# Two stages in one program: the attention's last chain interleaved with the first layer's entry, and the second half of the sequence produced backward

**Profile.** How to read it: one execution, slowest core, us unless ns; L and a number is a source line. 1 busy time by engine, 2 the same in 40 slices (tenths; PEclk the granted TensorE clock), 3 DMA queues, 4 the chain that set the end, 5 groups by cost and what they waited for, 6 DMA issues and landing times.

```text
span 1129.1 us, 23952 instructions
## 1 busy us (share of the span) xinstructions
PE 1077.2 (95%) x10258; PEld 1026.1 (91%) x10258; DVE 546.2 (48%) x1082; ACT 398.6 (35%) x758; POOL 178.9 (16%) x225
## 2 busy tenths in 40 slices
PE   4899999999999849999999999999999999999998
PEld 3698888889889839999999999999999999999998
DVE  6777777777776235242222234265333435424221
ACT  2667666666676214231111112133212212211211
POOL 6343344444443100000000000000000000000000
PEclk9899999999999768999999999999999999999999
DMA  5122122222211143311002000021010010000001
GB/s 120 35 49 45 35 48 49 49 50 49 49 45 65 66 125 109 98 43 43 1 1 70 2 1 1 1 84 57 8 36 21 1 39 25 2 22 22 21 22 42
DMA packets 86544, 46.50 MB, mean 41 GB/s; under 512 B 53492, under 2 KB 84776, under 8 KB 86440
## 3 DMA queue, kind: packets, MB, share of 16 engines
q1 hardware_dynamic: 86440, 44.98, 14.3%
HBM read 35.53 MB, written 11.85 MB: 42 GB/s over the span
## 4 chain that ended last, share of the span: by engine, by line
PE 62%; DVE 1%; DMA 1%; SPq 0%; ACT 0%; issue 0%; DVEq 0%
PE dn L1392 9%; PE up L1394 9%; PE dn L1394 9%; PE up L1392 9%; PE dn L1393 9%; PE up L1393 9%; PE sd L1392 2%; PE sd L1393 2%; PE sd L1394 2%; PE sd L1449 1%; PE sd L1436 1%; DMA stage<-moe_V 0%; DMA stage<-moe_w_ch 0%; PE sd L1442 0%; DVE work L1308 0%; PE sd L1461 0%
## 5 line engine op out<-in xcount | busy, mean ns | idle before, releaser
L1296 DVE SCALAR_TENSOR_TENSOR hid_l<-up,hid_h 128x384 fp32r<-128x384 f32 x192 | 107.1, 558 | 377.2 <-ACT hid_h L1243 377.1
L1243 ACT ACTIVATE hid_h<-up 128x384 fp32r<-128x384 f32 x192 | 94.3, 491 | 504.1 <-PE up L1394 504.1
L1392 PE MATMUL dn<-w2h,hid_h 128*128 128x384 f32 x576 | 198.7, 345 | 0.4
L1392 PE MATMUL up<-act_h,w1h 128*128 128x384 f32 x576 | 194.2, 337 | 1.2 <-DVE act_l L1312 1.2
L1394 PE MATMUL up<-act_h,w1l 128*128 128x384 f32 x576 | 194.9, 338 | 0.0
L1393 PE MATMUL up<-act_l,w1h 128*128 128x384 f32 x576 | 194.1, 337 | 0.0
L1393 PE MATMUL dn<-w2l,hid_h 128*128 128x384 f32 x576 | 193.8, 337 | 0.0
L1394 PE MATMUL dn<-w2h,hid_l 128*128 128x384 f32 x576 | 193.7, 336 | 0.0
L401 DVE CAST_PREDICATED zi<-merge_mask,zb 128x512 f16<-128x512 uint8 x144 | 99.1, 696 | 25.7 <-PE zb L678 24.5
L1392 PEld LDWEIGHTS up<-act_h,w1h 128*128 128x128 f32 x576 | 108.8, 189 | 2.0 <-DVE act_l L1312 1.6
L1392 PEld LDWEIGHTS dn<-w2h,hid_h 128*128 128x128 f32 x576 | 108.1, 188 | 2.2 <-issue 1.6
(11 more groups left out here) (150 smaller groups left out, 1658.6 us busy)
## 6 DMA issues: line engine op xcount, KB each, us to landing
stage<-moe_w_ch SPq DMA_DIRECT2D x24, 384.0 KB, 3.8
kq_t<-q_t SPq DMA_DIRECT2D x24, 256.0 KB, 3.5
k_raw<-k SPq DMA_DIRECT2D x24, 192.0 KB, 3.4
v_in<-v SPq DMA_DIRECT2D x24, 192.0 KB, 3.2
x_rows<-x_sb SPq DMA_DIRECT2D x6, 384.0 KB
work<-x_sb SPq DMA_DIRECT2D x4, 576.0 KB, 3.9
work<-x_mem SPq DMA_DIRECT2D x4, 576.0 KB, 5.2
y_mem<-x_sb SPq DMA_DIRECT2D x12, 192.0 KB, 6.9
```

Source lines behind the costliest of these rows:

```text
L1243: nc.scalar.activation(hid_h[:, f % 2], up_b[f % 2][:, 0:HALF], ACT.Relu).then_inc(s_hh, 1)
L1296: nc.vector.scalar_tensor_tensor(hid_l[:, f % 2], up_b[f % 2][:, 0:HALF], 0.0, hid_h[:, f % 2], ALU.max, ALU.subtract).then_inc(s_hl, 1)
L1392: nc.tensor.matmul(bank, ah, bh, start=start, stop=False)
```

**Timings so far.**

- Median of 3 runs: 1131.04 us (1130.59 to 1131.32)
- The profiled execution's own time: 1130.91 us
- Its span, first to last instruction: 1129.1 us
- Mean granted clock of PE: 0.974
- PE busy: 1077.2 us, 95%
- DVE, ACT, POOL busy: 546.2, 398.6, 178.9 us

**Computes.**

```python
# attention: delta rule with a state of 48 x 48 per image and head
for t in range(S):
    y[t] = q[t] @ state
    state = state + beta[t] * outer(k_n[t], v[t] - k_n[t] @ state)
# layer 1: low rank mixing along the sequence, then an MLP
u = x + (x.T @ U @ V).T
x = u + relu(u @ w_ch1) @ w_ch2
# layer 2: real part of a 2D Fourier transform, a norm, then an MLP
u = x + real(fft(fft(x, axis=1), axis=2))
out = u + relu(norm(u) @ w2_ch1) @ w2_ch2
```

**Modification.**

- `attention` and `mlps` become one function `network` with one block. Semaphores of the layers get names `m_...`. Attention tensors that are needed only until slot 10 are laid out so that the layers' tensors may overlap them.
- The chain of pair 11 (slot 11) and `START` plus the first `step` are written in one hand order per engine. The entry uses six PSUM banks of the attention in rotation. `update` and `new_state`, and the gated keys behind them, are left out for pairs 10 and 11; in these two slots the output is added to x by DVE instead of copied by ACT.
- SP issues U, V and the first weight chunk once slot 9's last transposes and predicated copies are done. DVE makes three copies of U in slot 10, waiting for their loads.
- Queries of chunks 3 to 5 are read in backward order, and their Gram products get a second mask, so that outputs of chunk c land in tile 8 - c already mirrored. Position 384 needs a product of its own: `middle`, in slots 6 and 7, four products per image with one query column as the weights, and a copy of one row by ACT.
- `mirror_x`, `x_rows`, `x_mem`, `load_x`, POOL's copy back, and the second load of the identity are gone; the low rank reads and writes `x_sb` itself. U is still mirrored by SP.
- At the start POOL clears one tile of x (128 x 1536 values), the Gram mask's load grows from 128 to 256 KB, and one small load is added. The rest of the layers is the same text under new names.

```diff
+    backward = (j < C - i).astype(np.float32)
+    gram_mask = np.stack([np.concatenate([-strict, m], 1) for m in (strict, backward)], 1)
...
+def tile_of(c):
+    return c if c < NC // 2 else NC + NC // 2 - 1 - c
+def query_order():
+    forward = np.arange(HALF).reshape(-1, C)
+    backward = C * np.arange(NC // 2 + 1, NC + 1)[:, None] - np.arange(C)[None, :]
+    return np.concatenate([forward, backward]).reshape(-1)
...
-def mirror_x(sp, mem, x_sb, n):
-    x_rows, x_mem, s_spill = mem["x_rows"], mem["x_mem"], mem["s_spill"]
-    c, par, half = n // 2, n % 2, S // 2
-    cols = slice(2 * par * DM, 2 * par * DM + 2 * DM)
-    at = (c + NC // 2) * B * DM
-    sp.dma_start(x_rows[C * c:C * c + C, cols], x_sb[:, at + cols.start:at + cols.stop]).then_inc(s_spill, 16)
-    sp.wait_ge(s_spill, 16 * (U_MOVES + sum(X_MOVES[:n]) + 1))
-    first = 1 if c == 0 else 0
-    last = C * c + C - 1
-    if c == 0:
-        sp.dma_start(x_mem[0:1, cols], x_rows[0:1, cols]).then_inc(s_spill, 16)
...
+    up_b, dn_b, sd_b = zb, [xb[0], xb[1], pb[0]], [pb[1], cb[0], cb[1]]
+    start_b = [pb[1], xb[0], xb[1], pb[0], zb[0], zb[1]]
...
+            for g in range(2):
+                sp.wait_ge(s_nt[g], NPAIR)
+                sp.wait_ge(s_first[g], NPAIR)
+                sp.wait_ge(s_kt[g], NPAIR)
+            sp.wait_ge(s_kb, NPAIR - 2)
+            sp.wait_ge(side["s_spill"], 32)
+            sp.dma_start(u4[:, 0:HT, 0], side["U"][0:HALF].rearrange("(t p) r -> p t r", p=C)).then_inc(m_u, 16)
+            sp.dma_start(u4[:, HT:ST, 0], side["u_mem"].rearrange("(t p) r -> p t r", p=C)).then_inc(m_u, 16)
+            load(("V",))
+            load(("w", 0, 0))
+            load(("w", 0, 1))
+            for c in range(2, N_CHUNKS):
+                load(("w", 0, c))
+            for i in range(5):
...
+                def low_rank_copies():
+                    if s != NPAIR - 2:
+                        return
+                    dve.wait_ge(m_u, 32)
+                    for n in range(1, 4):
+                        last = nc.vector.tensor_copy(u4[:, :, n], u4[:, :, 0])
+                    last.then_inc(m_ready, 1)
...
+                if s == NPAIR - 1:
+                    right(1)
+                    right(0)
+                    staging(("V",))
+                    side_work(("g", 0))
+                    staging(("w", 0, 0))
+                    side_work(("h", 0, 0))
+                    side_work(("h", 0, 1))
+                    side_work(("h", 0, 2))
+                    side_work(("h", 0, 3))
+                    side_work(("h", 0, 4))
+                    residual(1)
+                    side_work(("h", 0, 5))
+                    staging(("w", 0, 1))
+                    residual(0)
+                    side_work(("turn", 0, 0, 0))
+                    side_work(("turn", 0, 0, 1))
+                    solution(1)
+                    side_work(("turn", 0, 0, 2))
+                    solution(0)
+                    output(1)
+                    step(0, 0, 0)
+                    output(0)
+                    return
...
+                def output(g):
+                    if not chain or it < NC - 1:
+                        return
+                    if s == NPAIR - 2:
+                        dve.wait_ge(s_mid_out[g], 2)
+                    x = x_part_of(x_sb, it, 2 * par + g)
+                    nc.vector.tensor_tensor(x, product(5, g), x, ALU.add).then_inc(s_y[g], 1)
                 def new_state(g):
                     if not chain:
+                        return
+                    if it == NC - 1:
+                        output(g)
                         return
                     dve.wait_ge(s_c[g], 6 * s + 6)
                     for o in range(2):
...
+                if what[0] == "V":
+                    for g in range(2):
+                        act.wait_ge(s_y[g], NPAIR - 1)
+                    v4 = buffer_of(what)
+                    nc.scalar.copy(vs[:, 0:HALF + 1], v4[:, 0:HALF + 1])
+                    nc.scalar.copy(vs[:, HALF + 1:S], v4[:, S - 1:HALF:-1]).then_inc(m_whi, 1)
+                    return
+                if what == ("table", 0):
...
+                def middle(g):
+                    if it != NC // 2:
+                        return
+                    act.wait_ge(s_blank, 1)
+                    act.wait_ge(s_mid[g], par + 1)
+                    nc.scalar.copy(x_part_of(x_sb, NC - 1, 2 * par + g)[0:1],
+                                   pb[g][0:1].rearrange("p (h d) -> p h d", h=H)[:, :, 0:D]).then_inc(s_mid_out[g], 1)
...
+                if s == NPAIR - 1:
+                    high(1, 0)
+                    high(0, 0)
+                    staging(("V",))
+                    staging(("w", 0, 0))
+                    side_work(("g", 0))
+                    solved(1)
+                    solved(0)
+                    staging(("w", 0, 1))
+                    high(1, 1)
+                    high(0, 1)
+                    side_work(("turn", 0, 0, 0))
+                    side_work(("turn", 0, 0, 1))
+                    side_work(("turn", 0, 0, 2))
+                    step(0, 0, 0)
+                    return
...
+                if USE[item] in (len(START), len(START) + 1):
+                    pe.wait_ge(s_y[USE[item] - len(START)], NPAIR)
+                if kind == "g":
+                    if n == 0:
+                        pe.wait_ge(m_ready, 1)
+                    pe.wait_ge(s_y[n % 2], NPAIR - 1 + n // 2)
...
+                def middle(g):
+                    if it != NC // 2:
+                        return
+                    pe.wait_ge(s_q_row, 16)
+                    pe.wait_ge(s_state[g], s - 1)
+                    pe.wait_ge(s_first_t[g], pp)
+                    pe.wait_ge(s_ntc[g], pp)
+                    for p in range(HP):
+                        last = nc.tensor.matmul(
+                            pb[g][0:1, C * p:C * p + C].rearrange("p (o d) -> p o d", d=DP)[:, :, 0:D],
+                            q_row[:, 2 * par + g, p:p + 1], state[par][:, g, p], start=True, stop=True)
+                    last.then_inc(s_mid[g], 1)
                 def update(g):
-                    if not chain:
+                    if not chain or it == NC - 1:
                         return
                     pe.wait_ge(s_y[g], s + 1)
...
+                if s == NPAIR - 1:
+                    old_values(1)
+                    old_values(0)
+                    side_work(("g", 0))
+                    solve(1, 0)
+                    solve(0, 0)
+                    side_work(("h", 0, 0))
+                    side_work(("h", 0, 1))
+                    side_work(("h", 0, 2))
+                    side_work(("h", 0, 3))
+                    side_work(("h", 0, 4))
+                    side_work(("h", 0, 5))
+                    check_back(1, 0)
+                    check_back(1, 1)
+                    check_back(0, 0)
+                    check_back(0, 1)
+                    side_work(("turn", 0, 0, 0))
+                    side_work(("turn", 0, 0, 1))
+                    side_work(("turn", 0, 0, 2))
+                    solve(1, 1)
+                    output(1, 0)
+                    output(1, 1)
+                    solve(0, 1)
+                    step(0, 0, 0)
+                    output(0, 0)
+                    output(0, 1)
+                    return
                 old_values(1)
```

More of the change, by code:

```diff
@@ L974, in sem, with two @@
     def sem(name):
-        return ctx.enter_context(nc.semaphore("m_" + name))
+        return ctx.enter_context(nc.semaphore(name))
+    def two(name):
+        return [sem(f"{name}{g}") for g in range(2)]
+    INITS = 7
+    NQ = 3
     NB = 3
@@ L995, in mlps @@
+    sb("level", [C, 22], F32)
+    u4 = sb("u4", [C, ST, 4, RANK], F32)
+    stage = sb("stage", [C, 2, SW], F32)
     low_rank = sb("low_rank", [C, 2, 4 * EW], F32R)
@@ new lines, in network @@
+    s_init = sem("s_init")
+    s_pads = sem("s_pads")
+    s_beta_ps = sem("s_beta_ps")
+    s_beta = sem("s_beta")
+    s_k = sem("s_k")
+    s_q = [sem(f"s_q{n}") for n in range(NQ)]
+    s_q_row = sem("s_q_row")
+    s_v = two("s_v")
+    s_sq = sem("s_sq")
+    s_ss = sem("s_ss")
+    s_sqrt = sem("s_sqrt")
+    s_eps = sem("s_eps")
+    s_rn = sem("s_rn")
+    s_kn = sem("s_kn")
+    s_bnow = sem("s_bnow")
+    s_kb = sem("s_kb")
+    s_kt = two("s_kt")
+    s_kev = two("s_kev")
+    s_gr = two("s_gr")
@@ new lines, in network @@
+    s_ge = sem("s_ge")
+    s_nh = two("s_nh")
+    s_nt = two("s_nt")
+    s_ntc = two("s_ntc")
+    s_first = two("s_first")
+    s_first_t = two("s_first_t")
+    s_keep = two("s_keep")
+    s_keep_t = two("s_keep_t")
+    s_z = two("s_z")
+    s_mg = two("s_mg")
+    s_x = two("s_x")
+    s_xev = two("s_xev")
+    s_c = two("s_c")
+    s_r = two("s_r")
+    s_rhi = two("s_rhi")
+    s_rlo = two("s_rlo")
+    s_x0 = two("s_x0")
+    s_rx = two("s_rx")
+    s_res = two("s_res")
+    s_w = two("s_w")
@@ new lines, in network @@
+    m_ready = sem("m_ready")
```

(41 more changed lines are left out.)

1694 lines of the change are left out of this document (794 added, 900 removed).

**After the run.** New time over old: 0.9734, so faster.

| | before | after |
|---|---|---|
| median | 1131.17 us (4 runs, 1130.59 to 1131.32) | 1101.11 us (4 runs, 1098.05 to 1103.28) |
| ratio | | 0.9734, 95% interval 0.9712 to 0.9756 |
| profiled execution / its span | 1130.9 / 1129.1 us | 1103.11 / 1101.3 us |
| mean granted clock | 0.974 (profiled execution) | 0.989, 0.989, 0.992, 0.994 (four runs) |

The kernel is 30 us faster. The four runs after lie in two pairs, 1103.1 and 1103.3 at clock 0.989, and 1098.1 and 1099.1 at 0.992 to 0.994; experiment 10 shows of what the difference is made.

What follows compares the result with a forecast made beforehand. PE bounds the kernel except around slot 11 and the 25.3 us before the first MLP product. 1130.9 - 33.0 + 3.0 (middle) + 0.4 (U) = 1101.3, + 8.2 (clock fall) = 1109.5 us; range 1099 to 1115.

Steps and rivals of the forecast that it cites:

- the clock's term: Slot 11 merged with the MLP entry: clock falls to half in the stretch t = 12.9 to 16.3, costing 8.2 us.
- the rival's 1101: Clock stays full through slot 11 merged with the MLP entry: 1101 us, chance 0.35.
- Where the kernel was bound: Between slot 11 and the first MLP product, 25.3 us: starting the MLP stage earlier comes off the total one for one.
- the weights: Weight chunk loads after the merged slot: costed at nothing; PE waits 1 to 3 us once if cover is gone.
- The layout of the merged slot: PE's order in slot 11 with the MLP entry: second step at t = 23.8, a gain of 33.0 us at full clock.
- Start of slot 11: Without ACT's output copy and two `update` (0.97 us), its start moves from 373.56 to 372.85.
- the middle: Eight fp32 products each in slots 6 and 7 for position 384: 3.0 us taken for both.
- The copies of U: DVE's three copies in slot 10, waiting for loads: cost 0 to 1.3 us, 0.4 taken.
- The forecast's case: Clock falls in slot 11 merged with the MLP entry: 1109.5 us, chance 0.4.
- hand order wait on loads: Second weight chunk loads late in slot 11, or slots 6 and 7 lose more: 1116.5 us, chance 0.12.
- The early fall, at the turns: Low clock starts at t = 12.9 in slot 11, doubling nine transposes and `solve`: 1110.9 us, chance 0.1.
- The two others: Loads cannot start before slot 11's chain ends: 1121 us, chance 0.02; clock stays low, slower than before: chance 0.01.

Runs made afterwards that it cites:

- experiment 10: The changed kernel again without any edit, five runs for its spread: 1102.17 us.
- experiment 3: Changed kernel plus eleven unread products of 384 columns filling PE's idle stretch behind `solve(1, 1)`: 1098.95 us.
- experiment 5: Changed kernel with `solution(1)` moved ahead of the turns' low halves on DVE: 1097.59 us.
- experiment 1: Changed kernel without the `middle` products and row copies of position 384 in slots 6 and 7: 1098.84 us.
- experiment 9: Changed kernel without the unused 22-column tensor that pads the memory layout ahead of the layers' large tensors: 1103.08 us.
- experiment 8: Changed kernel plus seventeen unread transposes of 128 columns in PE's idle stretch behind `solve(1, 1)`: 1099.05 us.
- the even order: Changed kernel with a new hand order of slot 11 on PE, DVE and ACT, `g` split around the first solves, copies of U late: 1094.96 us.
- 6: Changed kernel with the three copies of U moved behind `merge(2, 0)` in slot 10: 1101.59 us.
- two even orders: Changed kernel with slot 11's hand order rewritten, 1094.96 us; the same with `check_back(0, 0)` also ahead of the six h, 1095.06 us.
- 4: Changed kernel plus three unread products of 384 columns after each of the four half `check_back`: 1101.24 us.

**Why the forecast came out as it did.**

1109.5 us were predicted, 1103.11 profiled, 1101.11 the median. The direction and the mechanism of the 30 us were right; the clock's term was too large. That the median equals the rival's 1101 is luck: no run lies there, they are at 1098 to 1099 and at 1103. By the steps:

- **Where the kernel was bound: right.** Of the 27.8 us by which the span is shorter, 25.5 are there at the second step (429.26 to 403.80), 0.4 more at the `g` of image 1, since the second step no longer starts at the low clock, and 1.9 come after it (below). The first `up` is at 397.46 (396 to 400 named). PE has no gap over 1.24 us from 370 on and none over 0.2 after the second step, so the weights cost nothing, as forecast.
- **The layout of the merged slot: right.** At full clock experiment 3 gives t = 24.2 for the second step where 23.8 was laid out, and 0.4 of it is the filling's. That its absolute place, 396.65 + 3.4 = 400.05, is at 399.94 there is partly luck, since that slot began 0.5 us ahead of the forecast. The idle time before `output`, by `solution(1)` standing behind two low halves, was there as laid out, and experiment 5 removed over half of it (1.48 to 0.65).
- **Start of slot 11: 1.1 us earlier than forecast**, 375.12 instead of 373.56 - 0.71 + 3.4 = 376.25. Of this 0.8 is the middle: "I take 3.0" measured 2.2 (experiment 1), nearer to the low end than to the row of the same shape. The prediction named a reason, one column of weights instead of 128, and gave it too little weight; a weight load of these products takes 0.08 us, of `old_values` 0.19, but that this is the cause was not tried. A further 0.57 is the kernel's start, 52.58 to 52.01 for slot 0, and that is scatter: other executions of the changed kernel have up to 52.71 (experiment 10). From slot 0 to slot 11 it took 320.98 us before and 323.11 now; of these 2.13 the middle is 2.2 and the copies 0.4, so the dropped output copy and updates gave 0.5, where 0.71 was forecast. The copies of U cost the forecast 0.4 us, but by luck. They were to be free (0.6 us within 0.7 of slack) unless a load came late; no load did, and they took 1.1.
- **The clock: the step that was mis-sized.** "I expect the clock to fall there too", 8.2 us. It fell in the profiled execution, and cost 28.7 - 23.8 = 4.9. Two things were wrong. The place: the cause named was the stretch from t = 12.9 to 16.3 with its idle time, and the fall was placed at about 392; it came at 388.3, t = 13.2, before PE had seen the 1.24 us without work. And the return: "some 3.4 us of further steps before the clock returns"; it returned inside `output(0)` at 402.0, ahead of them, although those products are narrow too. The 3.3 us lie in the return: the further steps lost nothing of their 1.7, and `output(0)` took 3.3 us instead of 2.7 where 2.4 more were charged. Together 3.5 less, and 0.2 went back because `output(1)` started later than laid out. The row with 12.25 busy us at 0.50 was read as if narrow products never bring the clock back; here the 384-column products of one step came before them. That these brought it back is the likeliest reading, and no run took them away.
- **The forecast's case came in two sizes, and the rival's was not seen.** Of nine executions of the changed kernel five took 1102.2 to 1103.7 us at 0.988 to 0.990, and four 1098.1 to 1099.1 at 0.992 to 0.995. The quick ones are not the rival "the clock holds": the one profile among them has a low stretch of 3.4 us (experiment 10). They are even below its 1101.3, and mostly below the 1099 at which the range ends. For the profiled one of them it adds up so: 1101.3 - 2.2 (start of slot 11 at 374.01 for 376.25) + 1.6 (second step at t = 25.4 for 23.8) - 1.9 (the rest, below) = 1098.8, against 1098.82.
- **The rest of the kernel: 1.9 us shorter, not forecast.** From the `g` of image 1 to the end of the span it was 1129.1 - 469.9 = 659.2, and is 1101.3 - 443.96 = 657.3. The items are 82.19 apart for 82.44, with the same products a little closer (18 of them in 3.12 us for 3.14). Experiment 9 excludes the padding for all but 0.04 per item; the cause of these 1.9 us stays open.
- **The sum**: 1109.5 - 1.1 (start of slot 11) - 3.3 (clock) - 1.9 (rest) = 1103.2, against 1103.11.
- **Rivals.** No hand order wait on loads: no PE idle time in the slot has a DMA as its releaser. ACT did wait 1.5 us for the second weight chunk, until 384.40, but then 2.1 more for DVE, so it cost nothing. The early fall, at the turns (1110.9), had the place right for the profiled execution and the price wrong; against one reason for it, that transposes do not count, stands experiment 8. The two others left no trace.

**What to carry to other kernels.**

A serial chain between two dense stages is worth interleaving for two reasons, the idle time and the clock, and here the second was up to 8.5 of 14 us. Look for PE's idle times in and ahead of the low stretch and shorten them first, by the order of the queue that releases PE (one line on DVE: 0.8 us less idle time; the even order: 6 to 7 us from median to median). Where an edit lies beside a clock whose fall moves from execution to execution, read it from the length of its own stage, and run enough executions to see both kinds.

**What was not expected of the hardware.**

**The clock fell while PE was busy, and not at the same place in every execution.** Falls were seen at 388.3 and 393.0 of the same program, the second in the midst of 1 us windows with PE busy 1.00. Before both lie the 0.93 us gap ahead of h and narrow products, and before the second a gap of 1.48 us ahead of `output(1)`, 2.5 us earlier, as well. Five traces have this merged slot unaltered (the changed kernel twice, experiments 1, 6 and 9), and the clock fell in all five: at t = 13.2 or 13.3 with 13.7 us at 0.50 in three of them, and at t = 18.6 or 19.0 with 3.4 us in two. In the one trace each with the idle stretch filled by products, with it shortened, and of the two even orders it did not fall in the slot. What decides between the two places, no run shows; experiments 3, 4 and 8 each add work, so that idle time and what PE runs change together.

**DVE and POOL stretch each other.** Timeline of the changed kernel, DVE and then POOL, and last the durations of POOL's L653 over the whole kernel (lowest, median, highest in ns):

```profile
382.64 1.78 DVE L742 TENSOR_TENSOR w1l<-stage,w1h 128x768 fp32r<-128x768 f32 x1
384.46 1.02 DVE L758 TENSOR_TENSOR x_sb<-xb,x_sb 128x384 f32<-128x384 f32 x2
...
387.72 0.95 DVE L742 TENSOR_TENSOR w2l<-stage,w2h 128x768 fp32r<-128x768 f32 x1
```

```profile
378.41 0.91 POOL L644 TENSOR_TENSOR r_lo<-v_in,r_hi 128x384 bf16<-128x384 f32 x1
382.60 2.69 POOL L653 TENSOR_TENSOR v_in<-v_in,x 128x384 f32<-128x384 f32 x2 [3.28 <-ACT x L1110]
387.96 1.48 POOL L644 TENSOR_TENSOR r_lo<-v_in,r_hi 128x384 bf16<-128x384 f32 x1 [2.67 <-ACT r_hi L1105]
```

```profile
L653 POOL TENSOR_TENSOR v_in<-v_in,x x24: 996/1001/1717, 60.4 to 383.6; 128x384 f32<-128x384 f32 x24
```

The first weight subtraction took 1.78 us beside POOL's work, 0.96 in the earlier trace rows. Of POOL's two instructions in its 2.69 us the first kept its 1.00, and the second, begun at 383.6 while the subtraction still ran, took 1.72. The second subtraction kept its 0.95, and POOL's instruction beside it went from 0.91 to 1.48. So the one that began first kept its time each time, and the other was stretched. The additions of h, with one operand in PSUM, kept their 0.5. The Trainium skill, "GPSIMD Engine Reference", section 8. Key points, says that GpSimd shares its SBUF interfaces with VectorE and contends with instructions that have two inputs in SBUF; the trace agrees. The 0.8 us stood in DVE's queue ahead of the additions of h, on the chain to the turns. The layout of the prediction took 0.96 for it and still had the turns right, because another term was off the other way: the four halves of `check_back` took PE 3.67 us where 4.2 were laid out, and the wait for DVE, PE's gap of 0.39, stands in the room so gained.
